# Sinkhorn inverses in PSUM and four gate steps per iteration, in an attention + MoE + MLP kernel

### What does this kernel compute?

```python
def _moe_ref(x, w_gate, w1, w2):
    N, D = x.shape                       # 2304, 512
    E = w_gate.shape[1]                  # 8
    logits = x @ w_gate
    logits = logits - logits.max()
    P = np.exp(logits)
    for _ in range(8):
        P /= P.sum(1, keepdims=True) + 1e-09
        P /= P.sum(0, keepdims=True) + 1e-09
        P *= N / E
    out = np.zeros((N, D), dtype=np.float32)
    for e in range(E):
        h = np.maximum(x @ w1[e], 0.0)
        ye = h @ w2[e]
        out += P[:, e:e + 1] * ye
    return out
```

### What was edited?

The reciprocals of the row sums and of the column sums are written to unused columns of PSUM bank 7 (from 64 and from 32 on) instead of SBUF, so that each division of the gates (a multiplication by the inverse) reads `gate` from SBUF and the inverse from PSUM. The row reciprocal moves behind the wait for ScalarE's copies, to the step of the division. The factor N/E is folded into the addition of epsilon, which saves one operation on the column inverse. An iteration has four steps, behind tiles 1 to 4 and 5 to 8: row sums, row division, column part, column division. The column sum on TensorE follows tiles 4 and 8 instead of 3 and 8. A pad keeps the addresses of the other buffers.

```diff
--- before.py
+++ after.py
@@ -77,8 +77,8 @@
         gate = sb("gate", [P, TILES, E])
         gate_part = sb("gate_part", [P, TILES, E])
         row_sum = sb("row_sum", [P, TILES])
-        row_inverse = sb("row_inverse", [P, TILES])
-        col_sum = sb("col_sum", [P, 3, E])
+        col_sum = sb("col_sum", [P, 2, E])
+        sb("apart", [P, TILES + E])
         top = sb("top", [P, 4])
         wg_raw = sb("wg_raw", [P, KT, E])
         s_and_b = sb("s_and_b", [P, 2])
@@ -163,7 +163,8 @@
         FIRST_GB = [[2, 3], [6, 7]]
 
         YB, HB, GB = 0, 2, 6
-        COLB = 7
+
+        COLB, COL_INVERSE, ROW_INVERSE = 7, 32, 64
 
         consts_ready, ones_ready = sem("consts_ready"), sem("ones_ready")
         v_in = sem("v_in")
@@ -230,7 +231,10 @@
         block = ctx.enter_context(nc.Block())
 
         SINKHORN_UNITS = [(1, 0), (1, 1), (2, 0), (2, 1)]
-        COLUMN_SUMS = [(g, u, t) for g, u in SINKHORN_UNITS for t in (3, UT - 1)]
+
+
+        SINKHORN_STARTS = (1, 5)
+        COLUMN_SUMS = [(g, u, t + 3) for g, u in SINKHORN_UNITS for t in SINKHORN_STARTS]
         assert len(COLUMN_SUMS) == SINKHORN_ITERATIONS
         UNSCALED = PER_EXPERT
         FIRST = UNSCALED + 1
@@ -970,29 +974,28 @@
                 link(nc.vector.tensor_tensor(gate_part[:], by_token[:, :, 0:E], gate_part[:], ALU.add))
                 nc.vector.tensor_reduce(top[:, 0:1], gate_part[:], AX.XY, ALU.max).then_inc(top_part, 1)
 
-            def row_inverses():
+            def row_sums():
                 link(nc.vector.tensor_reduce(row_sum[:], gate[:], AX.X, ALU.add))
                 link(nc.vector.tensor_scalar(row_sum[:], row_sum[:], EPS, None, ALU.add))
-                link(nc.vector.reciprocal(row_inverse[:], row_sum[:]))
-
-            def rows_divided():
-                link(nc.vector.tensor_tensor(gate[:], gate[:], row_inverse[:].unsqueeze(2).to_broadcast([P, TILES, E]),
+
+            def rows_divided(g, u):
+                inverse = bank(COLB)[:, ROW_INVERSE:ROW_INVERSE + TILES]
+                dve.wait_ge(g_raw_ready, (g * QUADS + u) * 2 + 1)
+                link(nc.vector.reciprocal(inverse, row_sum[:]))
+                link(nc.vector.tensor_tensor(gate[:], gate[:], inverse.unsqueeze(2).to_broadcast([P, TILES, E]),
                                              ALU.mult))
 
             def column_part():
                 nc.vector.tensor_reduce(col_sum[:, 0, :], gate[:].rearrange("p t e -> p e t"), AX.X, ALU.add
                                         ).then_inc(col_part, 1)
 
-            def column_inverses(i):
+            def columns_divided(i):
+                inverse = bank(COLB)[:, COL_INVERSE:COL_INVERSE + E]
                 dve.wait_ge(col_full, i + 1)
-                link(nc.vector.tensor_scalar(col_sum[:, 1, :], bank(COLB, E), EPS, None, ALU.add))
-                link(nc.vector.reciprocal(col_sum[:, 2, :], col_sum[:, 1, :]))
-                link(nc.vector.tensor_scalar(col_sum[:, 2, :], col_sum[:, 2, :], float(N / E), None, ALU.mult))
-
-            def columns_divided(i):
-                done = nc.vector.tensor_tensor(gate[:], gate[:],
-                                               col_sum[:, 2, :].unsqueeze(1).to_broadcast([P, TILES, E]), ALU.mult)
-                link(done)
+                link(nc.vector.tensor_scalar(col_sum[:, 1, :], bank(COLB, E), EPS, float(E / N), ALU.add, ALU.mult))
+                link(nc.vector.reciprocal(inverse, col_sum[:, 1, :]))
+                link(nc.vector.tensor_tensor(gate[:], gate[:], inverse.unsqueeze(1).to_broadcast([P, TILES, E]),
+                                             ALU.mult))
                 if i == SINKHORN_ITERATIONS - 1:
                     nc.vector.tensor_copy(top[:, 3:4], top[:, 2:3]).then_inc(gate_final, 1)
 
@@ -1038,18 +1041,17 @@
 
                 if (g, u) not in SINKHORN_UNITS or t is None:
                     return
-                if (g, u, t) == (*SINKHORN_UNITS[0], 0):
+                if (g, u, t) == (*SINKHORN_UNITS[0], SINKHORN_STARTS[0]):
                     dve.wait_ge(gate_exp, 1)
-                if t in (0, 5):
-                    row_inverses()
-                if t in (1, 6):
-                    rows_divided()
-                if t in (2, 7):
-                    column_part()
-                if t in (3, 8):
-                    column_inverses(COLUMN_SUMS.index((g, u, t)))
-                if t in (4, 8):
-                    columns_divided(COLUMN_SUMS.index((g, u, 3 if t == 4 else 8)))
+                for first in SINKHORN_STARTS:
+                    if t == first:
+                        row_sums()
+                    if t == first + 1:
+                        rows_divided(g, u)
+                    if t == first + 2:
+                        column_part()
+                    if t == first + 3:
+                        columns_divided(COLUMN_SUMS.index((g, u, t)))
 
             def scaled_then_shared(dst, y, tile):
```

### What does the profiler show before the change?

One profiled execution on the slowest core, in us unless ns is written; L12 is line 12 of the kernel. 1 busy time (PEld: TensorE's weight loads), 2 busy tenths in 40 slices (PEclk: granted clock), 3 DMA queues, 4 the chain that ended last, 5 costly groups with the idle time before them and its releaser, 6 DMA issues.

```text
span 1749.4 us, 27331 instructions
## 1 busy us (share of the span) xinstructions
PE 1739.2 (99%) x10257; PEld 1516.6 (87%) x10257; DVE 916.5 (52%) x1371; ACT 710.0 (41%) x1564; POOL 609.1 (35%) x380
## 2 busy tenths in 40 slices
PE   9999999999999999999999999999999999999999
PEld 7888888898889888888889888988888888888887
DVE  4846645445544445445544454455446555555555
ACT  5544465344434443444344443444343222222222
POOL 1263334434444344444444344344441001111100
PEclk9999999999999999999999999999999999999999
DMA  9431111111211111111211111112000000000002
GB/s 282 119 74 44 40 37 37 37 37 36 58 38 36 48 36 36 36 36 45 51 36 48 36 36 36 36 36 58 26 24 25 13 25 25 25 24 24 0 0 108
DMA packets 71776, 78.81 MB, mean 45 GB/s; under 512 B 7984, under 2 KB 59184, under 8 KB 71728
## 3 DMA queue, kind: packets, MB, share of 16 engines
q1 hardware_dynamic: 71728, 78.15, 16.6%
HBM read 73.42 MB, written 4.72 MB: 45 GB/s over the span
## 4 chain that ended last, share of the span: by engine, by line
PE 97%; DVE 1%; SPq 1%; DMA 0%; ACT 0%; issue 0%; DVEq 0%
PE PS L1221 95%; PE PS L1241 1%; DVE acc L1016 1%; DMA k_raw<-k_dram 0%; PE PS L1455 0%; DVE gate L993 0%; SPq L413 0%; ACT g_raw L617 0%; DVE gate L979 0%; SPq L437 0%; SPq L430 0%; SPq L418 0%; PE PS L1425 0%; DVE col_sum L983 0%; DVE row_inverse L976 0%
## 5 line engine op out<-in xcount | busy, mean ns | idle before, releaser
L1221 PE MATMUL PS<-w_hi,h_hi 128*128 128x512 f32 x1440 | 563.5, 391 | 1.3 <-DVE acc L1016 1.3
L1221 PE MATMUL PS<-w_hi,h_lo 128*128 128x512 f32 x1440 | 561.0, 390 | 0.0
L1221 PE MATMUL PS<-w_lo,h_hi 128*128 128x512 f32 x1440 | 560.8, 389 | 0.0
L1021 DVE SCALAR_TENSOR_TENSOR acc<-PS,gate,acc 128x512 f32<-128x512 f32 x504 | 377.8, 750 | 267.1 <-PE PS L1221 267.1
L694 ACT ACTIVATE h_hi<-PS 128x576 fp32r<-128x576 f32 x256 | 167.0, 653 | 675.1 <-PE PS L1221 674.4
L1221 PE MATMUL PS<-a_parts,g_parts 128*128 128x288 f32 x3072 | 438.1, 295 | 0.0
L1221 PEld LDWEIGHTS PS<-a_parts,g_parts 128*128 128x128 f32 x3072 | 419.3, 188 | 5.3 <-issue 0.4
L617 ACT ACTIVATE g_raw<-PS 32x256 f32<-32x256 f32 x992 | 373.1, 376 | 14.5 <-PE PS L1221 0.4
L1002 DVE SCALAR_TENSOR_TENSOR h_lo<-PS,h_hi 128x576 fp32r<-128x576 f32 x256 | 193.8, 757 | 323.5 <-ACT h_hi L694 323.4
L1221 PEld LDWEIGHTS PS<-w_hi,h_hi 128*128 128x128 f32 x1440 | 270.4, 188 | 57.7 <-DVE acc L1016 3.8
L1221 PEld LDWEIGHTS PS<-w_hi,h_lo 128*128 128x128 f32 x1440 | 270.3, 188 | 57.4
(11 more groups left out here) (131 smaller groups left out, 1051.8 us busy)
## 6 DMA issues: line engine op xcount, KB each, us to landing
stage<-moe_w_dram SPq DMA_DIRECT2D x96, 512.0 KB, 4.8
k_raw<-k_dram SPq DMA_DIRECT2D x8, 512.0 KB, 6.1
q_raw<-q_dram SPq DMA_DIRECT2D x8, 512.0 KB, 6.0
v_raw<-v_dram SPq DMA_DIRECT2D x8, 512.0 KB, 6.1
stage<-moe_w_in_dram SPq DMA_DIRECT2D x16, 256.0 KB, 2.8
stage<-moe_w_out_dram SPq DMA_DIRECT2D x8, 512.0 KB, 3.2
out_dram<-acc SPq DMA_DIRECT2D x16, 256.0 KB, 2.2
p_twice<-p_dram SPq DMA_DIRECT2D x8, 64.0 KB, 4.8
```

Source lines behind the costliest of these rows:

```text
L1021: return nc.vector.scalar_tensor_tensor(out=dst, in0=y, scalar=share, in1=dst, op0=ALU.mult, op1=ALU.add)
L1221: return nc.tensor.matmul(dst, lhsT, rhs, start=start, stop=stop)
```

### How fast was the old version?

| | before |
|---|---|
| time, median of 3 runs | 1751.69 us |
| the profiled execution, its own time | 1751.18 us |
| its span in the trace | 1749.4 us |
| TensorE matmul busy | 1739.2 us, 99% |
| weight loads busy | 1516.6 us, 87% |
| VectorE busy | 916.5 us, 52% |
| ScalarE busy | 710.0 us, 41% |
| GpSimd busy | 609.1 us, 35% |
| granted TensorE clock | 1.0 throughout |
| DMA | 78.81 MB, 45 GB/s on average |

### What was predicted before the run?

TensorE was taken to bound almost everywhere, except where VectorE delays it in the four Sinkhorn units; 4.6 us removable stall less 0.4 us remaining gives 4.2 us saved, 1747.5 us, 8 times in 10 within 1746.4 to 1749.4.

### What happened to the run time?

The edit hardly moved the run time (-0.23%).

| | before | after |
|---|---|---|
| time, median of 17 runs | 1751.90 us | 1748.29 us |
| ratio | | 0.9977, 95% interval 0.9969 to 0.9984 |
| the four Sinkhorn units, first output to first output of the unit behind them | 85.61 us | 81.76 us |
| TensorE idle in that stretch | 2.85 us | 0.02 us |

The kernel became 0.23% faster by the ratio. The profiled execution of after spans 1748.3 us; its first 20 us show a granted TensorE clock of 0.83 where before shows 1.00, and it reaches the first Sinkhorn unit at 137.60 instead of 134.84 us. Behind the last Sinkhorn unit both executions need the same: 1749.4 - 220.45 = 1528.95 us before, 1748.3 - 219.36 = 1528.94 us after.

What follows compares the result with a forecast made beforehand.

Steps and rivals of the forecast that it cites:

- removable stall: In the four Sinkhorn units, 4.6 us of the 7.37 us extra, from SBUF gate divisions that end only with GpSimd's operation.
- The term that stays: Column-sum products hold TensorE up 0.43 us in mid-unit and about 0.25 at the end, 2.7 us over four units.
- the epsilon addition of the row sums: Stays in SBUF, meets GpSimd's cast at tile 5 of the two units with Q = 0; estimated stall 0.2 us each.
- The steps fit: In the Sinkhorn units, each of the four gate steps on VectorE, at most 0.75 us, fits in a tile.
- the new wait: VectorE's wait for ScalarE's copies is over by about 136.0, two microseconds early.
- the likeliest: Kernel faster by over 0.2%, below 1748.2 us: chance 0.68; within 0.2%: 0.28; slower: 0.04.
- The way to slower: PSUM operand doesn't free the division, the blocked step exceeds its tile, about 0.3 us more per unit: 1753 us; slower 0.04.

### Why was the prediction right?

**Main cause.** The kernel is faster because the gate divisions are no longer held by GpSimd. With both inputs in SBUF, a division of 128 x 144 that started during a GpSimd cast or subtraction ended only with it, up to 1.81 us instead of 0.31; the output addition behind it came late, TensorE's bank was not free, and TensorE stood. With the inverse in PSUM every division takes 0.30 or 0.31 us, beside GpSimd's running work too. The four Sinkhorn units, the stretches of nine output tiles in which VectorE also balances the gates, fell from 85.61 to 81.76 us together. With the inverses in PSUM alone and the old steps it was 81.57 us; with the new steps alone and the inverses in SBUF 85.75 us; and with the old kernel left as it was but GpSimd's work nearly removed 81.05 us, with SBUF divisions of 0.30 us. Those three together leave no room for the order of the steps, for the saved column operation or for a slowness of SBUF operands by themselves. The new order is, if anything, the longer one: by 0.19 us with the inverses in PSUM (81.76 against 81.57), by 0.14 us with them in SBUF (85.75 against 85.61), from one profiled execution each.

The Trainium skill, "SBUF — State Buffer", section "SBUF: two separate sides", gives a mechanism for it: VectorE and GpSimd share one pair of SBUF ports, taken as an exclusive lock for a whole instruction by whichever starts first, on VectorE's side by an operation in a two-port mode or, against a GpSimd operation that reads SBUF, by one with two SBUF inputs. The traces agree: held divisions end 0.16 to 0.18 us behind GpSimd's operation, while the output addition, with one input in PSUM, keeps its 0.69 us, and the reciprocal its 0.26 us. The second unit before the change agrees on who starts first. There a division began just ahead of a GpSimd subtraction and kept its 0.31 us, and it was the subtraction that took 2.56 us instead of 2.40:

```profile
170.03 0.31 DVE L993 TENSOR_TENSOR gate<-gate,col_sum 128x144 f32<-128x144 f32 x1
...
170.04 2.56 POOL L551 TENSOR_TENSOR w_lo<-stage,w_hi 128x1024 fp32r<-128x1024 f32 x1
```

**What bounds.** The prediction said that TensorE bounds nearly everywhere, and that the four Sinkhorn units cost 7.37 us over four plain units, 4.6 us of it removable stall. The place and the bound were right; the removable stall was 7.37 - 2.98 = 4.39 us by the products' cost measured below. TensorE's idle time in the stretch went from 2.85 to 0.02 us; the rest of the gain (3.85 - 2.83 = 1.0 us) was counted as busy: the same 458 matmuls were busy for 82.76 us before and 81.74 us after. Whoever had read idle time alone would have forecast 2.8 us.

**The term that stays: the column-sum products.** Forecast at 0.68 us a unit, 2.7 us in all. A little small: with the addition of epsilon to the row sums left out, so with no step held, the four units take 81.22 us, 2.98 us over four plain ones (78.24 us), which is 0.37 us for each of 8 products. Taking the products away brought the stretch to 78.63 us and undisturbed units to the 19.56 us of a plain one, so these 2.98 us are the products and TensorE's wait around them. The two halves of the term were off in opposite directions, and its total was close partly by luck: 0.43 us were forecast for the product in mid-unit and 0.25 for the one at the end, and 0.36 and 0.37 us were measured. How much of it is waiting for VectorE stays open: in the first unit after the change the column part ends at 142.66 us and the product's weight load starts at 142.72, and the weight loads of the 8 products waited 2.3 us in all.

**What is left of the holding: the epsilon addition of the row sums.** The prediction named it as the one SBUF-to-SBUF operation that would meet GpSimd's cast behind tile 5 of the first and third unit, at 0.2 us each. It did, lasting 0.94 us in the first unit and 0.63 us in the third instead of 0.18, and together the meetings cost 0.54 us instead of 0.4. A meeting costs only what the slack of a tile doesn't take up: 0.76 us of holding in the first unit made it about 0.4 us longer (20.72 against 20.29 us), 0.45 us in the third about 0.1 us (20.42 against 20.32 us).

**The steps fit, and the new wait costs nothing.** Each step, at most 0.75 us, was to fit behind its tile, and ScalarE's copies to be over two microseconds before the row reciprocal wants bank 7. The undisturbed units bear the first out: they take 20.29 to 20.33 us, what the products alone explain. For the second, in the first unit the copy in question ended at about 138.8 us and the row reciprocal started at 140.87, and the eight row reciprocals have 0.0 us of idle time before them in sum.

**The sum.** Forecast 4.6 - 0.4 = 4.2 us and 1747.5 us. Measured 3.85 us in the stretch, and 1748.29 us, 3.61 us under before by medians (0.9977 of it, 0.9969 to 0.9984, by the paired runs). The missing 0.35 us in the stretch is accounted for by the two terms above, sized 0.28 and 0.14 us too small, less 0.07 us of rounding in the 4.6 (7.37 - 2.7 = 4.67). That the kernel is more than 0.2% faster, which was called the likeliest, holds by the ratio but not clearly: the interval reaches 0.9984, and 1748.29 us lies just above the 1748.2 us that was named as the line. The way to slower that was named, a PSUM operand that doesn't free the division, is ruled out by the divisions of 0.30 us beside running GpSimd operations.

### What carries over to other kernels?

Look for VectorE operations whose maximum is several times their median, and lay them beside GpSimd's timeline: if their ends coincide with GpSimd's ends, moving one small operand to PSUM gives a two-input operation back its own length, and no rescheduling was needed for it here. For an operation with one input, writing the result to PSUM did the same for a multiplication of 128 x 8 (0.17 us instead of 0.50). Whether that also frees the epsilon addition of the row sums, worth 0.54 us, was not tried. Price the stall by the length of the stage against an undisturbed stage of the same work (85.61 against 78.24 us), not by idle time (2.85 us), and subtract the work that stays in the stage. A held operation costs only what goes beyond the slack of the buffer behind it (0.76 us of holding cost 0.4 us, 0.45 us cost 0.1).

### What did the runs show of the hardware?

- A small operation on VectorE can be held for several times its length: 128 x 144 with two SBUF inputs, 0.30 us alone, 1.79 us beside a 2.41 us GpSimd subtraction. Which operations are held, in these traces: the division, an SBUF-to-SBUF addition of a constant on only 18 columns (0.94 instead of 0.18 us) and an SBUF-to-SBUF multiplication by a constant on 8 (0.50 instead of 0.17 us). Which are not: a reciprocal from SBUF to SBUF (0.26 us), a sum over the tiles from SBUF to SBUF (0.43 us), and operations that read one input from PSUM (the output addition, 0.69 us) or write to PSUM (the same multiplication, 0.17 us).
- The holding goes by who starts first: a division that began 0.01 us ahead of a GpSimd subtraction kept 0.31 us, and the subtraction took 2.56 instead of 2.40 us.
- Reading the small operand from PSUM had no price: 304 ns against 297 to 304 ns from SBUF with GpSimd out of the way.
- A column-sum product of 8 columns, with the wait around it, costs TensorE 0.37 us, more than a quarter of an output tile (1.36 us), though it multiplies only 8 columns.
